# An attention and mixture-of-experts kernel on one core: w2's sums sooner, S4 behind C11's gating, a semaphore per stored tile, and the third pair's sums on GpSimd

## The edit

- `w2`'s sums are made earlier in the unit on VectorE and ScalarE; GpSimd's low part of them waits for the low part of C22 as well; in the caching units `first_low` waits for the unit before the last only, not for the fifth product of the last one.
- S4 of the gated values stands behind C11's gating and M7's difference, on all three engines; what waits for C11's and C12's buffers is changed accordingly.
- Each stored tile of the first pair has its own semaphore; tiles 0 and 1 are stored ahead of w2's sums, and an eviction waits for the tiles that it overwrites.
- The third pair's sums of x and their low parts are made by GpSimd and no longer by VectorE.
- The transposition of the gates is one unit later, and the last M3 of the second matrix has banks 6 and 7.

```diff
         gated = sem("gated")
-        out_done = sem("out_done")
+        tile_out = [sem(f"tile_out{t}") for t in range(TILES)]
         gT_done = sem("gT_done")
...
-        def stores_before(p, t):
-            return sum(len(pieces(i // TILES, i % TILES)) for i in range(TILES * p + t))
-
...
         GATED_UNIT = GATE_UNIT + 1 + ROUNDS // 2
-        GT_UNIT = GATED_UNIT + 1
+        GT_UNIT = GATED_UNIT + 2
...
-        def y_bank(m, d):
+        def y_bank(u, m, d):
+            if m == M3 and u == UNITS - 1:
+                return ps[:, 6 + d, 0:BLK]
             return persistent(m, d) if m in (M2, M5) else rolling(d)
...
-            def store(p):
-                for t in range(TILES):
-                    sp.wait_ge(y_taken, TILES * (sums_before(MLP_UNITS + EXPERTS * CHUNKS * (p + 1)) - 1) + t + 1)
-                    for at, n in pieces(p, t):
-                        b, tg, r = at // SEQ, at % SEQ // ROWS, at % ROWS
-                        rows = out.rearrange("(b p t) d -> b t p d", b=BATCH, t=TG)[b, tg, r:r + n, :]
-                        o = at - (TILES * p + t) * P
-                        sp.dma_start(rows, acc[o:o + n, t, :]).then_inc(out_done, 16)
+            def store_tile(t):
+                sp.wait_ge(y_taken, TILES * (sums_before(FIRST_S) - 1) + t + 1)
+                for at, n in pieces(0, t):
+                    b, tg, r = at // SEQ, at % SEQ // ROWS, at % ROWS
+                    rows = out.rearrange("(b p t) d -> b t p d", b=BATCH, t=TG)[b, tg, r:r + n, :]
+                    o = at - t * P
+                    sp.dma_start(rows, acc[o:o + n, t, :]).then_inc(tile_out[t], 16)
...
                     store_factors(u - 1)
+                    store_tile(0)
+                    store_tile(1)
                     store_sums(u - 1)
-                    store(0)
+                    for t in range(2, TILES):
+                        store_tile(t)
                     for f in range(4, PRODUCTS):
...
             store_block(STAGES - 1, C12)
-            sp.wait_ge(out_done, 16 * stores_before(1, 0))
+            for t in range(TILES):
+                sp.wait_ge(tile_out[t], 16 * len(pieces(0, t)))
             for i in range(2):
...
                 pool.wait_ge(b_hi, u + 1)
-                if u >= FIRST_S:
+                if u >= FIRST_S or caches(u - 2):
                     pool.wait_ge(m_done, PRODUCTS * (u - 1))
...
                 pool.wait_ge(t2_hi, u - MLP_UNITS + 1)
+                pool.wait_ge(rest_lo, 2 * u + 2)
                 nc.gpsimd.tensor_tensor(raw2_parts[:, u % 2].rearrange("p i d -> p (i d)"),
...
+            def factor_sum(i):
+
+                s = STAGES - 1
+                a11, a12, a21, a22 = blocks(x, s)
+                if i == S1:
+                    nc.gpsimd.tensor_tensor(whole(s, S1), a21, a22, ALU.add).then_inc(xsum, 1)
+                elif i == S2:
+                    pool.wait_ge(xsum, 4 * s + 1)
+                    nc.gpsimd.tensor_tensor(whole(s, S2), whole(s, S1), a11, ALU.subtract).then_inc(xsum, 1)
+                elif i == S3:
+                    pool.wait_ge(xsum, 4 * s + 2)
+                    nc.gpsimd.tensor_tensor(whole(s, S3), a11, a21, ALU.subtract).then_inc(xsum, 1)
+                else:
+                    pool.wait_ge(xsum, 4 * s + 3)
+                    nc.gpsimd.tensor_tensor(whole(s, S4), a12, whole(s, S2), ALU.subtract).then_inc(xsum, 1)
+
+            def factor_low(i):
+
+                s = STAGES - 1
+                pool.wait_ge(xc_hi, PRODUCTS * s + i + 1)
+                nc.gpsimd.tensor_tensor(low(s, i), whole(s, i), high(s, i).bitcast(F32), ALU.subtract)\
+                    .then_inc(xc_lo, 1)
+
             for u in range(FIRST_S):
...
                     sum_low(u - 1, M6, s2r[:, :], 2)
-                    sum_low(u - 1, M3, graws[:, AT2[M3], 1, :], 3)
-                    sum_low(u - 1, M7, graws[:, AT2[M7], 1, :], 4)
+                    sum_low(u - 1, M7, graws[:, AT2[M7], 1, :], 3)
                 if u == FIRST_S:
...
                     gated_low(u, M1, g11r[:, :], 0)
+                if u > FIRST_S:
+                    sum_low(u - 1, M3, graws[:, AT2[M3], 1, :], 4)
                 if u + 1 < UNITS:
                     first_low(u + 1)
+                if u < UNITS:
+                    made = before_last(u)
+                    for i in LATE_SUMS_AT.get(made, ()):
+                        factor_sum(i)
+                    for i in LATE_SPLITS_AT.get(made, ()):
+                        factor_low(i)
                 if u < UNITS:
...
                     sum_high(w, M6, s2r[:, :], 2)
-                    sum_high(w, M3, graws[:, AT2[M3], 1, :], 3)
-                    sum_high(w, M7, graws[:, AT2[M7], 1, :], 4)
+                    sum_high(w, M7, graws[:, AT2[M7], 1, :], 3)
                 if v >= 2 and last_chunk(v - 2):
...
                     gated_high(u, M1, g11r[:, :], 1)
+                if uses:
+                    sum_high(w, M3, graws[:, AT2[M3], 1, :], 4)
+                if makes:
                     if u + 1 < UNITS:
...
                     rest_high(u - 1, C22)
+                if caches(u - 1):
+                    weight_sums_high(u - 1)
                 if 1 <= u < FIRST_S - 1:
...
                 nc.scalar.activation(m5s[:, :], side_bank(u), ACT.Copy).then_inc(snap, 1)
-                if caches(u - 1):
-                    weight_sums_high(u - 1)
                 take_x2(u, 3)
...
                 share = gate[:, TILES * p + t, e:e + 1]
-                if e == 0:
-                    dve.wait_ge(out_done, 16 * stores_before(p, 0))
-                    nc.vector.tensor_scalar(acc[:, t, :], ps[:, t, :], share, None, ALU.mult).then_inc(y_taken, 1)
-                else:
-                    nc.vector.scalar_tensor_tensor(acc[:, t, :], ps[:, t, :], share, acc[:, t, :], ALU.mult, ALU.add)\
-                        .then_inc(y_taken, 1)
+                nc.vector.scalar_tensor_tensor(acc[:, t, :], ps[:, t, :], share, acc[:, t, :], ALU.mult, ALU.add)\
+                    .then_inc(y_taken, 1)
...
                     if j == C11 and v >= 1:
+                        dve.wait_ge(ssum, 4 * (v - 1) + 3)
+                    if j == C12 and v >= 1:
                         dve.wait_ge(ssum, 4 * v)
...
                 v = chunk(u)
-                s4 = graws[:, AT2[M3], 1, :]
                 dve.wait_ge(gg, 4 * v + 4)
...
                 nc.vector.tensor_tensor(s2r[:, :], s1r[:, :], g11r[:, :], ALU.subtract).then_inc(ssum, 1)
+
+            def gated_last_sum(u):
+
+                v = chunk(u)
                 dve.wait_ge(ssum, 4 * v + 2)
...
                     dve.wait_ge(y_done, TILES * FIRST_S)
-                nc.vector.tensor_tensor(s4, g12r[:, :], s2r[:, :], ALU.subtract).then_inc(ssum, 1)
+                nc.vector.tensor_tensor(graws[:, AT2[M3], 1, :], g12r[:, :], s2r[:, :], ALU.subtract).then_inc(ssum, 1)
...
                     dve.wait_ge(b_done, 2 * PRODUCTS * (v - 1) + 2 * AT2[M7] + 2)
+                else:
+                    dve.wait_ge(y_done, TILES * FIRST_S)
                 nc.vector.tensor_tensor(graws[:, AT2[M7], 1, :], g11r[:, :], c21[:, :], ALU.subtract)\
...
                 else:
-                    src, dst = rolling(d), eacc[:, j, d, :]
+                    src, dst = y_bank(u, m, d), eacc[:, j, d, :]
                     dve.wait_ge(b_done, done + d + 1)
...
                     if v == 0:
-                        dve.wait_ge(out_done, 16 * stores_before(1, 0))
+                        for t in range(2 * BLK * j // D, (2 * BLK * (j + 1) - 1) // D + 1):
+                            dve.wait_ge(tile_out[t], 16 * len(pieces(0, t)))
                     else:
...
                 if not uses:
+                    weight_sums(w)
                     take_rest(w, C22)
-                    weight_sums(w)
                     take_sum(u, 0)
...
                 else:
+                    gated_last_sum(w)
                     if ends:
...
                     evict(w, M6)
-                for i in LATE_SUMS_AT.get(made, ()):
-                    factor_sum(s, i)
-                for i in LATE_SPLITS_AT.get(made, ()):
-                    factor_low(s, i)
                 if uses:
...
                     side_split(u, C11)
+                    if caches(u - 1):
+                        weight_sums(u - 1)
                     if u == 0:
...
                     take_rest(u - 1, C22)
-                if caches(u - 1):
-                    weight_sums(u - 1)
                 take_sum(u, 0)
...
                 else:
-                    pe.wait_ge(s_lo, 4 * v + {M5: 1, M6: 2, M3: 3, M7: 4}[m])
+                    pe.wait_ge(s_lo, 4 * v + {M5: 1, M6: 2, M7: 3, M3: 4}[m])
                 for d in range(2):
...
                         pe.wait_ge(e_taken, 8 * v + 2 + d + 1)
+                    elif m == M3 and u < UNITS - 1:
+                        pe.wait_ge(e_taken, 8 * v + 4 + d + 1)
                     elif m == M3:
```

(4 more changed lines are left out.)

## What the kernel has to compute

```python
# attention, batch 4, heads 8, seq 576, head_dim 64
kv = einsum('bhsd,bhse->bhde', k, v)
out = einsum('bhsd,bhde->bhse', q, kv)
x = out / sqrt(mean(out * out, -1) + 1e-6) * g_norm          # reshaped to x: 2304 x 512
# MLP, d_ff 2048
h = x @ w_in
x = (maximum(h, 0) + alpha * minimum(h, 0)) @ w_out
# experts: 8, w1: 512 x 1024, w2: 1024 x 512
logits = x @ w_gate
P = exp(logits - logits.max())
for _ in range(8):
    P /= P.sum(1, keepdims=True) + 1e-9
    P /= P.sum(0, keepdims=True) + 1e-9
    P *= N / E
for e in range(E):
    out += P[:, e:e+1] * (maximum(x @ w1[e], 0) @ w2[e])
```

## Where the time went without the edit

| what | value |
|---|---|
| median of 3 runs | 1974.39 us (1972.51 to 1976.5) |
| the profiled execution: its time, its span | 1974.38 us, 1972.6 us |
| TensorE busy | 1928.8 us (98%) |
| VectorE busy | 1273.4 us (65%) |
| ScalarE busy | 816.2 us (41%) |
| GpSimd busy | 1274.3 us (65%) |
| TensorE busy in 0 to 100 us (attention) | 87.3 of 100 us |
| TensorE busy in 600 to 1000 us | 395.43 of 400 us |
| TensorE busy in 1000 to 1400 us | 395.17 of 400 us |
| TensorE busy in 1930 to 1972.6 us | 28.91 of 42.6 us |
| TensorE in the chain that ended last | 92% |

### One profiled run, no edit

One profiled execution on the slowest core, in us unless ns is written; L12 is line 12 of the kernel. 1 busy time (PEld: TensorE's weight loads), 2 busy tenths in 40 slices (PEclk: granted clock), 3 DMA queues, 4 the chain that ended last, 5 costly groups with the idle time before them and its releaser, 6 DMA issues.

```text
span 1972.6 us, 30569 instructions
## 1 busy us (share of the span) xinstructions
PE 1928.8 (98%) x10836; PEld 1798.2 (91%) x10836; DVE 1273.4 (65%) x2122; ACT 816.2 (41%) x1500; POOL 1274.3 (65%) x964
## 2 busy tenths in 40 slices
PE   8999999999999999999999999999999999999997
PEld 7889888898878888888889999999999999999996
DVE  4655556554565433444457777889877777777775
ACT  5644444444443444444433333333433333333332
POOL 2766566565667777777646766766675676676673
PEclk9999999999999999999999999999999999999998
DMA  9422222123666777777787777777777777777773
GB/s 246 119 75 65 65 65 72 58 72 117 234 225 222 259 241 250 245 245 240 259 270 223 225 238 223 237 230 214 219 238 244 223 228 227 229 232 240 221 234 99
DMA packets 306903, 388.01 MB, mean 197 GB/s; under 512 B 21152, under 2 KB 209728, under 8 KB 306752
## 3 DMA queue, kind: packets, MB, share of 16 engines
q1 hardware_dynamic: 306032, 386.03, 62.1%
q10 hardware_dynamic: 720, 0.03, 0.0%
HBM read 288.91 MB, written 97.07 MB: 196 GB/s over the span
## 4 chain that ended last, share of the span: by engine, by line
PE 92%; DVE 3%; POOL 1%; DMA 1%; issue 1%; ACT 1%; SPq 1%; DVEq 0%; ACTq 0%
PE ps L1628 14%; PE ps L1630 14%; PE ps L1631 14%; PE ps L1692 8%; PE ps L1694 8%; PE ps L1693 8%; PE ps L1658 7%; PE ps L1660 7%; PE ps L1659 7%; DMA qkv<-in_v 1%; PE ps L1522 1%; PE ps L1505 1%; POOL w1l L697 0%; POOL w2p L704 0%; DVE hh L1159 0%
## 5 line engine op out<-in xcount | busy, mean ns | idle before, releaser
L1628 PE MATMUL ps<-ring_parts,w1h 128*128 128x384 f32 x1552 | 529.2, 341 | 3.1 <-DVE hh L1158 2.8
L1631 PE MATMUL ps<-ring_parts,w1l 128*128 128x384 f32 x1552 | 521.2, 336 | 0.0
L1330 DVE TENSOR_TENSOR eacc<-ps,eacc 128x384 f32<-128x384 f32 x500 | 312.3, 651 | 163.9 <-PE ps L1694 163.9
L691 POOL TENSOR_TENSOR w1l<-raw,w1h 128x768 fp32r<-128x768 f32 x120 | 225.6, 1880 | 158.3 <-PE ps L1631 157.5
L1630 PE MATMUL ps<-x_parts,w1h 128*128 128x384 f32 x960 | 322.2, 336 | 0.0
L1628 PEld LDWEIGHTS ps<-ring_parts,w1h 128*128 128x128 f32 x1552 | 292.3, 188 | 28.5 <-DVE g11r L1279 9.6
L1692 PE MATMUL ps<-gparts,w2f 128*128 128x384 f32 x896 | 306.0, 342 | 7.8 <-DVE eacc L1328 4.1
L1694 PE MATMUL ps<-gparts,w2f 128*128 128x384 f32 x896 | 301.2, 336 | 0.0
L1693 PE MATMUL ps<-gparts,w2f 128*128 128x384 f32 x896 | 301.2, 336 | 0.0
L1631 PEld LDWEIGHTS ps<-ring_parts,w1l 128*128 128x128 f32 x1552 | 292.2, 188 | 0.0
L1658 PE MATMUL ps<-w2p,hh 128*128 128x512 f32 x672 | 266.0, 396 | 4.5 <-POOL w2p L704 4.5
(11 more groups left out here) (159 smaller groups left out, 3596.0 us busy)
## 6 DMA issues: line engine op xcount, KB each, us to landing
w2f<-w2c SPq DMA_DIRECT2D x448, 256.0 KB, 4.6
raw<-in_moe_w SPq DMA_DIRECT2D x192, 256.0 KB, 3.9
w1h<-w1c SPq DMA_DIRECT2D x64, 512.0 KB, 5.8
w1l<-w1c SPq DMA_DIRECT2D x64, 512.0 KB, 7.5
w2c<-w2p SPq DMA_DIRECT2D x96, 256.0 KB, 5.4
w1c<-w1h SPq DMA_DIRECT2D x32, 512.0 KB, 5.3
w1c<-w1l SPq DMA_DIRECT2D x32, 512.0 KB, 6.2
w2c<-t2h SPq DMA_DIRECT2D x32, 512.0 KB, 2.9
```

The source lines that it names most:

```text
L691: nc.gpsimd.tensor_tensor(w1l[:, u % 2, B22:T1, :].rearrange("p m c -> p (m c)"), r[:, KW:4 * KW], w1h[:, u % 2, B22:T1, :].rearrange("p m ...
L1330: nc.vector.tensor_tensor(dst, src, dst, ALU.add).then_inc(e_taken, 1)
L1628: nc.tensor.matmul(bank, wh, xh, start=(i in (M1, M5) or i == M2 and u <= FIRST_S) and kt == 0, stop=False, skip_group_check=True)
L1631: last = nc.tensor.matmul(bank, wl, xh, start=False, stop=kt == KH - 1, skip_group_check=True)
```

## A guess before measuring

TensorE, busy 98% of the span, was taken as the bound, so only gaps could be won: 5.5 + 3 + 3.5 + 1.5 = 13.5 us, of which 12 kept, giving 1962 us, range 1957 to 1970.

## Timing with the edit

The edit saved 1.5% of the run time.

The kernel after takes 1943.9 us (median of 4 runs, 1941.61 to 1946.19) against 1974.7 us before (4 runs, 1972.51 to 1976.5): ratio 0.9845, 95% interval 0.9827 to 0.9862, so 31 us or 1.6% less. The prediction was 1962 us with a range of 1957 to 1970: the direction is right, the gain is two and a half times the forecast, and the time lies outside the range. The profiled execution took 1941.61 us; its span is 1939.8 us.

The account below looks back on a forecast made before the run.

Parts of the forecast that it names:

- the term of w2's low parts: TensorE's waits for `w2p`, 4.5 us: GpSimd makes these low parts sooner; 3.5 us taken as gain.
- the tail: At the kernel's end: S4 leaves the path ahead of TensorE's releasing eviction, 1.24 us; with the last product's banks, 1.5 us.
- the stored tiles: Between the stages: first eviction needs only tiles 0 and 1; 4.1 us wait plus 3.3 us slow clock, 5.5 us taken.
- the two reasons: For `w2p`, 3.5 us together: `first_low` no longer waits for the fifth product, and w2's sums come sooner.
- The gates' transposition: One unit later VectorE is no longer behind: 3.1 us wait plus 1.8 us slow clock, 3 of 4.9 us taken.
- The third pair's sums on GpSimd: Moved from VectorE, they cost nothing: both engines have slack there and TensorE waits for neither.
- The way to the other side: 31 caching units: w2's sums on ScalarE await the previous store; 0.5 us each, 15.5 us, about 1978 us; slower 0.05.

## Looking back

### Why the prediction was wrong

The direction, the bound (TensorE) and most of the places were right. The size of the gain was not: 12 us forecast, 31 measured. The step that failed is the price of TensorE's waits, which was read from the idle time between matmuls. It made the term of w2's low parts too small (3.5 us) and put TensorE's waits for VectorE's gating at nothing outside the tail. A second step failed the other way and hid part of this: 5.5 us for the stored tiles, which gave nothing that can be told.

**The main cause: w2's sums, 18 us.** In the 32 units that make and store the cached factors, GpSimd makes in turn w2's low sums, w1's low parts and w2's low parts (a low part is what a factor's high part leaves over), and TensorE starts a unit's second matrix as soon as the last of these is there. The prediction took 4.5 us in 7 waits for them and kept 3.5. The weight loads showed 11.9 us in 26 waits in the same trace. With this part alone undone the kernel took 1963.1 us against 1943.9, 18.0 us more by the ratios, 13.2 of them in the caching units. Over all the units from the first pair to the end, the whole change took 28.1 us off the idle time between weight loads and 8.7 off that between matmuls. A matmul of 128x384 is recorded as 0.33 us long, but the next one starts 0.17 us later; so a delay shorter than about 0.16 us leaves no idle time between matmuls at all, and a longer one is seen without its first 0.16 us. A weight load is 0.19 us long at the same spacing and shows nearly all of it. The trace agrees on a steady unit: GpSimd's low part of w2 started every 15.88 us before (745.52, 761.40), and w2's low sums every 15.64 us after (739.95, 755.59). That is 0.24 us less in each of some fifteen plain units in a row, where the matmuls before show no wait for w2's low parts at all; the rest lies in the units that balance the gates and in the last ones of the stage. The Trainium skill says in "Perfetto Trace Analysis", Identifying the Most-Contended Engine, that matmul busy time is not a good measure of how near a kernel is to its bound, and that the weight loads' busy share (beside the arithmetic done) should be read; here the matmuls' share is 98% in both kernels, while the weight loads' rises from 91 to 92%.

**Of the two reasons that it named for this part, one was wrong.** The prediction said that GpSimd's wait for the fifth product held w2's low parts back, and that w2's sums come sooner. With that wait put back alone the kernel took 1944.5 us, no difference. The sums' earlier places on VectorE and ScalarE and GpSimd's added wait for C22's low part (C11 to C22 are a unit's four blocks of hidden values) did the work: without ScalarE's place 7.1 us of the gain were lost, without the added wait 10.1 us, and without both VectorE's place and the added wait 19.4 us, all of it; in the caching units alone 4.2, 5.1 and 14.6 us. The prediction did not price that added wait; beside the earlier places it was worth more than what the prediction gave the whole part. It keeps GpSimd's 2.4 us instruction from running ahead of VectorE's low part of C22, for which TensorE waited 5.7 us without it, all in the units that balance the gates.

**S4 behind C11's gating: 1.24 us of the tail forecast, 7.5 measured, and not in the tail.** S4 is the last of the four sums of gated blocks, for the second matrix. 59 of the 64 units of the last two pairs waited for C11's gating before the fifth product, 9.6 us on the weight loads, and no row of the matmuls' waits shows one. S4 took 1.26 us (median of 64) ahead of the gating and 0.62 us behind it. With S4 put back alone the kernel took 1952.5 us; its tail is as long as without (25.4 us in both). In the tail the last product's own banks gave 1.6 us by the traces. That is near the 1.5 of the prediction by luck: it had reckoned 1.24 of it from S4, which gave nothing there.

**A semaphore per stored tile: 5.5 us forecast, 0.8 measured alone, which is none within the error.** The prediction followed the one wait that ended last, the first eviction's 4.1 us. Behind it stood another of nearly the same length: S1, the first sum of gated blocks, waits for the stores of w2's high and low sums, which share a semaphore (S1 overwrites the high sums' buffer). With w2's sums late and the tiles' semaphores in place TensorE waited 4.1 us for that; with both undone 4.5 us for the tiles. The whole change brought TensorE's wait here to 3.3 us, and the granted clock no longer falls behind it (0.67 over 10 us before, a mixture of the levels of 1.2 and 2.4 GHz, against 1.00 after, some 3.3 us). But the tiles' part did not win that. With it alone undone TensorE waited 1.7 us and the clock stayed at 1.00: the earlier sums had done it, and putting the stores of tiles 0 and 1 ahead of the sums' store made S1's wait for that store 4.16 us where it had been 0.60.

**The gates' transposition: 3 us forecast, 2.6 measured, with an error of 4.** The wait of 3.1 us and the slow clock behind it are gone, but not all by this part. With the transposition alone put back TensorE waited 1.5 us for it, the clock stayed at 1.00, and the caching units took 1.5 us more. So the term comes to 1.5 to 2.6 us here; the rest went with other parts of the change.

**The third pair's sums on GpSimd: nothing forecast, and nothing measured on top of the others (1942.8 us with them back on VectorE), but for a reason that the prediction had not.** It said that VectorE has slack there. With S4 ahead of the gating it has not: with both put back the loss is 11.7 us instead of 7.5, and 160 us of these units hold 891 matmuls, against 912 with S4 alone put back. S4's move made room, so the other became superfluous.

**The way to the other side** (ScalarE waits for the previous store ahead of the fifth product's copy, 0.5 us a unit) did not come: the caching units became 15.3 us shorter.

What stays open: by how much VectorE's earlier place helps without GpSimd's added wait being changed (this was not run), what the 5 us are by which w2's part costs more in the times than in the caching units (the wait between the stages explains some 2.5), and 3 to 6 us of the sum. The parts undone one by one add up to 27.7 us (18.0 + 7.5 - 1.0 + 0.8 + 2.6 - 0.2), near the 31 measured, but costs under 4 us are within the error, and the kernel with only w2's sums and S4 changed (1947.9 us) leaves 6.1 us to the other parts, more than they cost when undone singly.

### What to carry to other kernels

When matmuls overlap in the trace, take the price of a wait from the weight loads' rows and from the number of matmuls in equal windows; idle time between matmuls hides a short wait in every unit, and 59 times 0.16 us is 9.6 us. Before a wait is counted as won, look for the next one at the same point: undo each part alone and undo pairs, since of two waits that end together only the removal of both pays, and of two reliefs of one engine the second may have nothing left to relieve. Moving a store ahead of another makes the other late: look who waits for it. Where GpSimd and VectorE both work on two inputs in SBUF, which one starts first can be worth a semaphore.

### What the runs showed of the hardware

VectorE's instructions with two inputs in SBUF (on-chip memory) took much longer here while GpSimd worked. A tensor_tensor on 128x144 took 2.20 us beside a GpSimd instruction of 2.40 us, and 0.31 us without; C22's low part 1.72 against 0.54 us. Sums with one input in PSUM (the matmuls' banks) kept their time beside GpSimd's work: 0.56 us for 128x384 at 556.84 us, with GpSimd at work from 556.35 to 559.03, and 0.55 us at 980.74 us in the kernel after, with GpSimd idle. The Trainium skill, "SBUF — State Buffer", Who interferes with whom, says that a VectorE instruction with two SBUF inputs contends with a GpSimd instruction that reads SBUF, and that what they share is an exclusive lock; the trace agrees, with VectorE's ends 0.17 and 0.43 us behind GpSimd's.

A wait of 3.3 us between the stages left the granted clock at 1.00 in the kernel after, and so did one of 1.7 us with the tiles' part undone. One of 4.1 us before was followed by 0.67 over 10 us, one of 4.1 us with w2's sums undone by 0.83, and one of 4.5 us with both undone by 0.66.
